# Joining the first inverse on TensorE, and moving two gram groups into the second chain

## What was changed

The last level of the first inverse (ROW 19 to 34 and its copy LOW) is dropped for pair 0. In its place stand two batches of matmuls for each of the two chunks: J1 multiplies the off-diagonal block (cut out and masked by ScalarE in CR) with a transposed half of the inverse (UP), ScalarE copies the result with a per-partition scale (turned), J2 multiplies again, and VectorE subtracts it from the transposed inverse. The J2 of chunk 1 stands after H2 of chunk 0. Chunk 1's and chunk 0's HY and H1 change places. The second gram groups of chunks 2 and 3 (GG 2 1, GG 3 1) move from before the solve into the chain of chunk 1, in other PSUM banks. Most filler matmuls are dropped. The small copy LOW 8 moves to GpSimd. Keys and queries come with padding rows (48 to 63 of each half) in DRAM, so each load covers 112 or 64 partitions and the memsets of the padding go. On SyncE, the loads after the keys and queries wait for one another.

```diff
+        j_bank = bank[6:8], (bank[0], bank[2])
...
-        seq += [("LT", 1, 0), ("LT", 1, 1), ("LV", 0), ("LV", 1), ("LK", 1)] + [("WL", n) for n in range(RG)] + [("VS", 0), ("VS", 1)]
-        seq += [("F", 3)] * 9 + [("SQ", 0), ("KS", 0), ("SQ", 1), ("KS", 1), ("KN", 0), ("KI", 0)]
+        seq += [("LT", 1, 0), ("LT", 1, 1), ("LV", 0), ("LV", 1), ("LK", 1)] + [("WL", n) for n in range(RG)]
+        seq += [("F", 3)] * 12 + [("SQ", 0), ("KS", 0), ("SQ", 1), ("KS", 1), ("KN", 0), ("KI", 0)]
...
-        seq += [("GQ", 0), ("GQ", 1), ("GC",), ("LOW", 0, EB), ("GG", 2, 0), ("LOW", 0, BB), ("GG", 3, 0), ("GG", 2, 1), ("GG", 3, 1)]
-        for n in range(4, 15):
-            seq += [("F", 3, R16 + n)] * 2
-        for n in range(1, ROWS + 1):
-            seq += [("ROW", 0, n)]
-        seq += [("XT", 0)] + [("F", 3, ROWS)] * 3
+        seq += [("CR",), ("GQ", 0), ("GQ", 1), ("GC",)]
+        seq += [("GG", 2, 0), ("GG", 3, 0)]
+        for n in range(1, R16 + 1):
+            seq += [("ROW", 0, n)] + [("F", 3, n)] * {R8 + 3: 2, R16: 2}.get(n, 0)
+            if n == R8:
+                seq.append(("LOW", 0, EB))
+        seq += [("VS", 0), ("VS", 1), ("UP",), ("J1", 0), ("J1", 1), ("XT", 0), ("J2", 0), ("F", 3, R16)]
...
-        beside0 = {(0, "H2"): [("PT", 0, 1, 1), ("SQ", 2)], (0, "H3"): [("KS", 2)], (0, "HY"): [("XL", 0, 0, T)],
-                   (1, "H1"): [("PT", 1, 0, 0), ("WS", 0)], (1, "H2"): [("PT", 1, 1, 0), ("WS", 1), ("SQ", 3)],
-                   (1, "H3"): [("PT", 1, 1, 1), ("WS", 2)], (1, "H4"): [("KS", 3), ("KN", 1), ("WS", 3), ("WT", 0), ("WT", 1)]}
-        for c, kinds in enumerate((("H2", "H3", "H4", "HS", "HY"), ("H1", "H2", "H3", "H4", "HY", "HS"))):
-            for kind in kinds:
-                seq += [(kind, c)] + [("F", 0, 1)] * (3 * (kind not in ("HS", "HY"))) + beside0.get((c, kind), [])
+        beside0 = {(0, "H2"): [("J2", 1), ("PT", 0, 1, 1), ("SQ", 2)], (0, "H3"): [("KS", 2)],
+                   (0, "HY"): [("XL", 0, 0, T)],
+                   (1, "H1"): [("PT", 1, 0, 0), ("WS", 0)], (1, "H2"): [("GG", 2, 1), ("PT", 1, 1, 0), ("WS", 1), ("SQ", 3)],
+                   (1, "H3"): [("GG", 3, 1), ("PT", 1, 1, 1), ("WS", 2)], (1, "H4"): [("KS", 3), ("KN", 1), ("WS", 3), ("WT", 0), ("WT", 1)]}
+        fill0 = {(0, "H3"): 2, (0, "H4"): 2, (1, "H4"): 2}
+        for st in ([(kind, 0) for kind in ("H2", "H3", "H4", "HS")] + [("H1", 1), ("HY", 0)]
+                   + [(kind, 1) for kind in ("H2", "H3", "H4", "HY", "HS")]):
+            kind, c = st
+            seq += [st] + beside0.get((c, kind), []) + [("F", 0 if c else 3, R16)] * fill0.get((c, kind), 0)
...
                 elif kind == "LK":
                     p = st[1]
...
+                    if p == 1:
+                        sp.wait_ge(v_ld[1], 16)
...
                 elif kind == "LV":
                     c = st[1]
-                    if c == 2:
+                    if c == 1:
+                        sp.wait_ge(kq_ld[1], 96)
+                    elif c == 2:
                         sp.wait_ge(v_ok, 1)
...
                 elif kind == "WL":
...
-                    if n >= RG:
+                    if n == 0:
+                        sp.wait_ge(k_ld[1], 16)
+                    elif n < RG:
+                        sp.wait_ge(w_ld[n - 1], 16)
+                    else:
                         sp.wait_ge(unit_ok, n - RG + 1)
...
+                elif kind == "J1":
+                    c = st[1]
...
+                    for n in range(c * U, c * U + U):
+                        for rows in HALVES:
+                            mm = pe.matmul(j_bank[c][0][rows, n * BB:n * BB + BB], corner[rows, n], upright[rows, n], start=True, stop=True)
+                    mm.then_inc(j1_full, 1)
+                elif kind == "J2":
+                    c = st[1]
+                    pe.wait_ge(j1_ok, c + 1)
+                    if c:
+                        pe.wait_ge(sp_free, 2)
+                    else:
+                        pe.wait_ge(xh16_ok, 1)
+                    for n in range(c * U, c * U + U):
+                        for rows in HALVES:
+                            mm = pe.matmul(j_bank[c][1][rows, n * BB:n * BB + BB], turned[rows, n], xt[rows, n, BB:SB], start=True, stop=True)
+                    mm.then_inc(j2_full, 1)
...
+                elif kind == "J1":
+                    c = st[1]
+                    act.wait_ge(j1_full, c + 1)
+                    act.wait_ge(vinit, 4)
+                    src = j_bank[c][0][:, c * U * BB:c * U * BB + U * BB].rearrange("p (u c) -> p u c", c=BB)
+                    for i in range(2):
+                        ins = act.activation(turned[:, c * U:c * U + U, SB * i:SB * i + BB], src, ACT.Copy, scale=marks[:, 2 + i:3 + i])
+                    ins.then_inc(j1_ok, 1)
...
+                elif kind == "UP":
+
+                    dve.wait_ge(solve, R16 + 1)
+                    dve.transpose(upright.rearrange("p u c -> p c u"), inv[:, 0:BB].rearrange("p c r -> p c r")).then_inc(up_ok, 1)
...
+                elif kind == "J2":
+
+                    c = st[1]
+                    dve.wait_ge(j2_full, c + 1)
+                    corr = j_bank[c][1][:, c * U * BB:c * U * BB + U * BB].rearrange("p (u r) -> p u r", r=BB)
+                    dve.wait_ge(xh16_ok, 1)
+                    dve.tensor_tensor(xt[:, c * U:c * U + U, BB:SB], xt[:, c * U:c * U + U, BB:SB], corr, ALU.subtract
+                                      ).then_inc(join_ok, 1)
```

More of the change, by code:

```diff
@@ L61, in build @@
         att, y0_bank, g0_bank = bank[6:8], bank[2:4], (bank[1], bank[4], bank[5], bank[3])
-        spare = bank[0], bank[2]
+        spare, second = (bank[0], bank[2]), (bank[1], bank[4])
+        j_bank = bank[6:8], (bank[0], bank[2])
         x_bank = (bank[0], bank[1], bank[5])
@@ L127, in build @@
         y_sb = sb("y_sb", [P, U, P])
-        gz, consts, padded = sem("gz"), sem("consts"), sem("padded")
+        corner = y_sb[:].rearrange("p w (two i) -> p (w two) i", two=2)
+        gz, consts = sem("gz"), sem("consts")
         vinit = sem("vinit")
@@ L320, in build @@
         for st in seq:
-            if st[0] == "GG" and st[1] == 3:
+            if st[0] == "GG" and st[1] < 4 and st != ("GG", 2, 0):
                 continue
@@ L377, in x_rows @@
                                 ).then_inc(x_ld, 16)
+        BOTH = slice(0, T + D)
         def load_kq(queue, p, e):
-            queue.dma_start(kqz(p)[LOW[0], e, 0:4], kq[p, e, 0].rearrange("d s (w t) -> d s w t", t=T)).then_inc(kq_ld[p % 2], 16)
-            queue.dma_start(kqz(p)[LOW[1], e, 0:3], kq[p, e, 1, :, 0:3].rearrange("d s (w t) -> d s w t", t=T)).then_inc(kq_ld[p % 2], 16)
-            queue.dma_start(kqz(p)[LOW[1], e, 4], kq[p, e, 1, :, 3].rearrange("d (w t) -> d w t", t=T)).then_inc(kq_ld[p % 2], 16)
+            queue.dma_start(kqz(p)[BOTH, e, 0:3], kq[p, e, BOTH, 0:3].rearrange("d s (w t) -> d s w t", t=T)).then_inc(kq_ld[p % 2], 16)
+            for h, rows in enumerate(HALVES):
+                queue.dma_start(kqz(p)[rows, e, 3 + h], kq[p, e, rows, 3].rearrange("d (w t) -> d w t", t=T)).then_inc(kq_ld[p % 2], 16)
         def other_blocks(engine, c):
@@ L399, in _ @@
                     _, i, e = st
[L400 to L405, removed]
+                    if i == 0:
+                        sp.dma_start(kq0[BOTH, e, 0:3:2], kq[0, e, BOTH, 0:3:2].rearrange("d s (w t) -> d s w t", t=T)
+                                     ).then_inc(kt0_ld[e], 16)
+                    else:
+                        sp.dma_start(kq0[BOTH, e, 1], kq[0, e, BOTH, 1].rearrange("d (w t) -> d w t", t=T)).then_inc(qt0_ld[e], 16)
+                        for h, rows in enumerate(HALVES):
+                            sp.dma_start(kq0[rows, e, 3 + h], kq[0, e, rows, 3].rearrange("d (w t) -> d w t", t=T)
+                                         ).then_inc(qt0_ld[e], 16)
                 elif kind == "LT":
                     _, p, e = st
-                    if p < 3:
-                        sp.wait_ge(padded, p)
-                    else:
+                    if p > 2:
                         for b in range(2):
@@ L522, in _ @@
                     pe.wait_ge(kq_ld[p % 2], 96 * ((p + 1) // 2))
-                    if c == 3:
-                        if g:
-                            pe.wait_ge(sp_free, 2)
+                    if p == 1 and g:
+                        if c == 2:
+                            pe.wait_ge(pt0_ok, 3)
+                        else:
+                            pe.wait_ge(sp_free, 4)
+                        bk, filled = second, (sp_full, sp_full)
+                    elif c == 3:
                         bk, filled = spare, (sp_full, sp_full)
@@ L546, in _ @@
                         else:
-                            pe.wait_ge(sp_free, 4)
+                            pe.wait_ge(j1_ok, 2)
                         pe.wait_ge(solve, st[2] + 1)
                     pe.matmul(bank[st[1]][:, :], warm[:, 0:P], warm[:], start=True, stop=True)
```

(78 more changed lines are left out.)

37 lines of the change are left out of this document (24 added, 13 removed).

## The computation

```python
# attention: B, H, S, D = 4, 8, 768, 48
k_n = k / (norm(k) + 1e-06)
for t in range(S):
    y[:, :, t] = einsum('bhd,bhde->bhe', q_t, state)
    v_old = einsum('bhde,bhd->bhe', state, k_t)
    state = state + beta_t * einsum('bhd,bhe->bhde', k_t, v_t - v_old)
# x: y as (3072, 384)
a = x @ w_a;  b = x @ w_b                 # 384 -> 1536
x = (a * b) @ w_out                       # 1536 -> 384
h = x @ w_in                              # 384 -> 2048
g = maximum(h, 0) + alpha * minimum(h, 0)
out = g @ w_out2                          # 2048 -> 384
```

## Baseline

| | |
|---|---|
| median of 3 runs | 1011.48 us (1010.95 to 1012.0) |
| the profiled execution's own time | 1011.05 us |
| its span | 1009.2 us |
| mean granted TensorE clock | 0.998 of full speed |
| TensorE busy (matmul) | 986.9 us, 98% |
| VectorE / ScalarE / GpSimd busy | 557.7 / 374.1 / 111.3 us |
| TensorE's share of the chain that ended last | 95% |
| first unit A starts in the span at | 67.72 us |

### Profiler output for the unedited kernel

One profiled execution on the slowest core, in us unless ns is written; L12 is line 12 of the kernel. 1 busy time (PEld: TensorE's weight loads), 2 busy tenths in 40 slices (PEclk: granted clock), 3 DMA queues, 4 the chain that ended last, 5 costly groups with the idle time before them and its releaser, 6 DMA issues.

```text
span 1009.2 us, 23146 instructions
## 1 busy us (share of the span) xinstructions
PE 986.9 (98%) x9823; PEld 828.3 (82%) x9823; DVE 557.7 (55%) x883; ACT 374.1 (37%) x698; POOL 111.3 (11%) x109
## 2 busy tenths in 40 slices
PE   5899999999999999999999999999999999999998
PEld 4468878897888898888888788889788888888898
DVE  7869764565765444676344495445477443322433
ACT  3345345552324342324343322434132433312433
POOL 4125554450000010000001000001000000000000
PEclk9999999999999999999999999999999999999999
DMA  9248889788965566875557786457666456766662
GB/s 219 77 147 284 287 277 286 246 289 261 268 188 158 168 204 202 233 228 173 160 161 234 210 249 182 153 160 219 192 185 188 142 158 196 225 191 193 192 191 80
DMA packets 88117, 203.34 MB, mean 201 GB/s; under 512 B 11568, under 2 KB 31152, under 8 KB 87536
## 3 DMA queue, kind: packets, MB, share of 16 engines
q1 hardware_dynamic: 87584, 201.56, 65.9%
q10 hardware_dynamic: 432, 0.30, 0.1%
HBM read 166.04 MB, written 31.46 MB: 196 GB/s over the span
## 4 chain that ended last, share of the span: by engine, by line
PE 95%; DVE 3%; issue 1%; DMA 1%; ACT 0%; SPq 0%; POOL 0%; DVEq 0%; POOLq 0%
PE bank L477 29%; PE bank L478 28%; PE bank L479 28%; PE bank L535 2%; PE bank L639 1%; PE bank L560 1%; PE bank L585 1%; PE bank L604 1%; PE bank L591 1%; PE bank L588 1%; PE bank L633 1%; PE bank L636 1%; DMA kq<-in_kq_dram 1%; PE bank L516 0%; PE bank L505 0%
## 5 line engine op out<-in xcount | busy, mean ns | idle before, releaser
L882 ACT CAST g_hi<-g_sb 128x512 fp32r<-128x512 f32 x168 | 104.2, 620 | 243.0 <-DVE g_sb L1161 152.8
L477 PE MATMUL bank<-x_hi,w_two 128*128 128x512 f32 x432 | 169.8, 393 | 0.0
L478 PE MATMUL bank<-x_lo,w_two 128*128 128x512 f32 x432 | 168.5, 390 | 0.0
L479 PE MATMUL bank<-x_hi,w_two 128*128 128x512 f32 x432 | 168.2, 389 | 0.0
L1166 DVE SCALAR_TENSOR_TENSOR g_sb<-f_sb,neg_alpha,e_sb 128x512 f32<-128x512 f32 x96 | 75.7, 789 | 165.4 <-ACT f_sb L877 165.3
L1172 DVE TENSOR_TENSOR g_lo<-g_sb,g_hi 128x512 fp32r<-128x512 f32 x168 | 121.2, 721 | 68.2 <-ACT g_hi L882 67.9
L477 PE MATMUL bank<-w_two,g_hi 128*128 128x384 f32 x384 | 130.8, 341 | 0.0
L479 PE MATMUL bank<-w_two,g_lo 128*128 128x384 f32 x384 | 128.8, 335 | 0.0
L478 PE MATMUL bank<-w_two,g_hi 128*128 128x384 f32 x384 | 128.6, 335 | 0.0
L1161 DVE TENSOR_TENSOR g_sb<-e_sb,bank 128x512 f32<-128x512 f32 x72 | 49.4, 686 | 137.3 <-PE bank L479 137.0
L477 PE MATMUL bank<-m_hi,w_two 128*128 128x512 f32 x288 | 115.8, 402 | 0.0
(11 more groups left out here) (126 smaller groups left out, 1360.2 us busy)
## 6 DMA issues: line engine op xcount, KB each, us to landing
w_two<-split_scratch SPq DMA_DIRECT2D x340, 384.0 KB, 3.5
split_scratch<-w_two SPq DMA_DIRECT2D x68, 384.0 KB, 4.5
v_raw<-in_v_dram SPq DMA_DIRECT2D x12, 384.0 KB, 4.3
out_dram<-o_sb SPq DMA_DIRECT2D x23, 192.0 KB, 3.7
kq<-in_kq_dram SPq DMA_DIRECT2D x10, 384.0 KB, 5.8
k_raw<-in_kr_dram SPq DMA_DIRECT2D x5, 768.0 KB, 6.7
w_ring<-in_win_dram SPq DMA_DIRECT2D x16, 192.0 KB, 4.3
w_ring<-in_wout_dram SPq DMA_DIRECT2D x16, 192.0 KB, 4.4
```

What stands on the lines that cost most here:

```text
L477: pe.matmul(dst, lhs_hi, rhs_hi, start=start, stop=False)
L478: pe.matmul(dst, lhs_hi, rhs_lo, start=False, stop=False)
L479: return pe.matmul(dst, lhs_lo, rhs_hi, start=False, stop=stop)
L882: act.copy(g_hi[:, j % GR], g_sb[:, j % GR]).then_inc(gh_ok, 1)
```

## Timing with the edit

Change in run time: +0.75%.

The change made the kernel slower: 1019.1 us, median of 6 runs (1014.48 to 1024.33), against 1010.89 us before (1009.8 to 1012.0, 6 runs). The ratio is 1.0075, 95% interval 1.0056 to 1.0095.

A forecast was written before the change was run, and what follows sets the result against it. The prologue plus a fixed remainder sets the time, VectorE's first inverse ending last. An 11 us early gain, less about 2.5 and 0.5, puts the first tile near 59 instead of 67.72; gain taken as 8: 1003.5 us, range 999.5 to 1008.5.

The forecast's parts named there:

- two batches of 0.9 us: In the join moved to TensorE: a first and a second join product, 0.9 us each, priced as the 64-row product.
- The sum for the first solve product: In the prologue: 13.7 us of VectorE join rows replaced by shorter steps, so a start near 31 instead of 42.3 us.
- transposes, copies and hand-overs: Around the join products: half transpose about 1.0 us, ScalarE's scaled copy about 0.8, hand-overs 4.5 to 5.
- less TensorE filler: In the chain: fewer fillers may leave TensorE's clock low, costing 1 to 2 us.
- The gram move: In the second chain: two gram groups of 1.85 us each replace fillers of 0.75, giving back about 2.5 us.
- The serial loads: On SyncE: eight weight loads end near 50 us, x needs 7 more: first tile near 59 or a few us later.

The follow-up runs named there:

- refilled kernel: The changed kernel with filler matmuls put back in TensorE's gaps and the four directly before the first join product taken out: 1012.42 us, ratio 1.0013 to the kernel before.

## Review

### Why the prediction was wrong

The forecast was a gain of 8 us; the kernel became 8.2 us slower (1019.1 against 1010.89 us). The first tile started at 75.83 us instead of 67.72. The main cause: the four batches of join products that the change puts on TensorE took 13.9 us of the chain that ended last, where the forecast had two batches of 0.9 us. With 1 of 16 units left in each batch the same kernel took 1008.1 us, 11.0 less. The second cause, tied to the first: the change took out most filler matmuls, and TensorE stayed at 1.2 GHz until 60 us, where the kernel before was at 2.4 GHz from 35 us on but for 3 us. With fillers put back the kernel after took 1012.4 us, 6.7 less.

**Two join batches were forecast, four stand on the chain.** The sum for the first solve product had one first and one second product. But the first products of both chunks stand one behind the other ahead of the second product (6.94 us for the two, then 3.41), and the second product of chunk 1 stands inside the first chain of products (3.53 us); the forecast gave it nothing. Four fillers between the gram groups and the join, 1.8 us, stood on the chain without a price too. So the first solve product started at 40.02 us instead of near 31.

**A join batch was priced at 0.9 us; it takes 3.5 at 1.2 GHz and 1.95 at 2.4.** The price is that of the state product, 64 records in 0.94 us at 2.4 GHz. At the same clock the join products are twice as dear: 54 ns a record at 1.2 GHz (6.94 us for 128) and 30 at 2.4 (3.87 us for 127), against 25 (1.54 us for 62) and 15. The state product uses all four combinations of row half and output half in turn, and loads 48 columns; the join products use two, the same half in and out, and load 64. Cut into 32 x 32 blocks on four parts of the array, a batch ran in 1.90 us at 1.2 GHz instead of 3.5, but TensorE stood still for about 2 us behind each, and that kernel took 1015.7 us. Which of the differences makes the uncut products slow was not tried by itself. With the batches emptied the first solve product started at 29.97 us, near the 31 of the forecast: transposes, copies and hand-overs together were about right, this term was wrong.

**The clock was priced at 1 to 2 us, as an aside; putting fillers back brought 6.7.** The forecast called it a risk of "less TensorE filler", outside its sum. In the kernel before, with its fillers left out and nothing else changed, the time went to 1019.57 us, 8.6 us more, with the inverse ending at the same time and a product of the chain taking 1.50 us instead of 0.88. The error was to read the state product's duration from a kernel whose fillers had raised the clock, for a kernel without them. The Trainium skill, TensorE: Matmul & The Clock Gate, section What's actually happening, states that "the default state is throttled, and activity releases the throttle"; the trace agrees for the fillers: the first nine of the kernel before take 4.02 us, 0.43 each, and ten of the later ones 2.04 us, about 0.2 each. For join products it does not, as the next paragraph has it.

**The join products do not raise the clock.** 9.6 us of like products, in place of fillers of the kernel before, left it at 1.2 GHz (1015.0 us). With a filler after every fourth unit of the join it stayed low for 26 us with TensorE always busy (1023.7 us). So half clock makes the batches dearer, and they fill time in which nothing raises it. That they also bring a high clock down is not shown: with fillers put back it fell near 31.4 us, but behind a short idle stretch, and with the batches emptied it fell near 30.9 us just so. In that kernel with fillers put back the second product of chunk 0 took 3.54 us and that of chunk 1 1.99. Four batches at 2.4 GHz are still some 7.8 us (an estimate, from 1.95 each), and 7.0 us is what emptying them brought with fillers and free weight loads (1012.0 to 1005.0 us). This is why the refilled kernel, at 1012.4 us, is no faster than the kernel before.

**The gram move was about right.** 2.5 us were forecast for moving two gram groups into the second chain; alone in the kernel before the move cost 3.8 us. The price of 1.85 us for a group came from a row at 1.2 GHz; in the second chain a group takes 1.10 to 1.14 us, but ScalarE's emptying stands between the two for 1.8 us. With the join on TensorE it made no difference (1012.0 us with it, 1011.8 without, both with fillers and free loads), since there the groups would stand in the way ahead of the join.

**The serial loads were a true wait, but not this kernel's.** The forecast put them level with the chain. In the kernel after the last of them was issued 8.4 us ahead of the loads of x, and issuing all loads at once gave 1021.1 us, no gain. With fillers back and the join emptied they did bind: 1010.6 us with them, 1005.0 without.

**What stays open.** The refilled kernel's times spread over 6 us and more (1009.4 to 1016.9) even without the serial loads. The clock's changes of level don't come at the same point in each execution (the second product of chunk 1 took 1.99 us in one profile of the refilled kernel and 3.53 in that with free loads), but how much of the spread that is was not measured. What brings the clock down near 31 us was not settled, nor where the idle time of 2 us behind each batch of 32 x 32 blocks comes from. What in a join product fails to raise the clock was not taken apart further than its form.

### What to carry to other kernels

Matmuls that compute nothing can be what a critical chain stands on: before taking fillers out, or reading a TensorE duration for a forecast, read the granted clock of that stretch and ask what will hold it in the new order. Price small products from rows of the same form (halves used, columns loaded and moved), at the clock that they will have: 64 records were 0.94 us in one form and 1.95 in another, both at 2.4 GHz, and 3.5 at 1.2. And count the batches on the chain, for all chunks, before pricing one. When one engine's stage is moved, empty it in an experiment first: the emptied kernel shows about the most that a faster version of it can bring, here 1005.0 us (with fillers and free loads) against the 1011.7 of the kernel before beside it.

### What the runs showed of the hardware

TensorE can be busy without a gap and still be at 1.2 GHz: 64 x 64 float32 products with 16 columns moved, 9.57 us of them back to back, with a granted clock of 0.50 throughout, where 512-column fillers in the same place had raised it. In this profile the granted clock's column shows 1.00 up to the first change of level, also where rows run at the pace of 1.2 GHz (in the kernel before, fillers 0.43 us apart until 34.9 us, then about 0.2); the spacing of equal instructions is the surer sign. The ten loads of x, 16 to 48 KB each, took SyncE 7.7 us to issue, so a short transfer behind a queue of them is not short. A batch of join products in 64 x 64 form took 3.5 us at 1.2 GHz; as twice as many 32 x 32 products on four parts of the array its records ran in 1.90 us, with idle stretches of about 2 us between batches that no wait explains.
